# Another order for the first three units, and the last low part of the first matrix on TensorE

### What is the reference?

```python
# x: (4, 4096, 192), weight_gen: (4, 4096, 8, 7), w_in: (192, 2048), w_out: (2048, 192)
w = np.exp(weight_gen - np.max(weight_gen, axis=-1, keepdims=True))
w = w / (np.sum(w, axis=-1, keepdims=True) + 1e-09)
x_pad = np.concatenate([np.zeros((B, 6, D), dtype=np.float32), x], axis=1)
x_unf = x_pad[:, np.arange(S)[:, None] + np.arange(7)[None, :]].reshape(B, S, 7, 8, 24)
x = np.einsum('bshk,bskhg->bshg', w, x_unf).reshape(B * S, D)
h = x @ w_in
out = (h * (1.0 / (1.0 + np.exp(-h)))) @ w_out
```

### What was edited?

ScalarE does four activations of unit 0, not three, ahead of rounding the output matrix, and rounds its two parts in another order; the output matrix is loaded by one queue in four transfers with a semaphore each. TensorE makes the low parts 6 and 7 of the first matrix and ScalarE takes them, where VectorE made them in one subtraction. VectorE subtracts two chunks at a time in the first two units. In unit 2 TensorE splits the first pair's high part and does both leftover pairs of unit 1 ahead of its low part. The rounding and splitting of x, the convolution steps and the taking of the first output stand at other places in units 0 to 2. The warm-up products are six, not eight.

```diff
-    LOW_PIECE = PIECES - 1
-    WARM_PRODUCTS = 8
+    WARM_PRODUCTS = 6
...
-            bank = (h_bank[0], h_bank[1], *out_a, *out_b)[k]
+            bank = (h_bank[0], h_bank[1], *out_a, *out_b, *out_a)[k]
...
-            load_w_out(sp, 0)
-
-            sp.wait_ge(early_low_rem_moved[0], MOVES)
+
+            sp.wait_ge(first_low_ready, 2)
+            load_w_out(0)
+            load_w_out(1)
...
             for unit in range(EARLY):
...
-                if unit == 0:
-                    load_w_out(pool, 1)
...
                 pe.wait_ge(lows_taken, TOGETHER)
+                for k in range(TOGETHER, CHUNK_PAIRS):
+                    make_low(k)
                 clear_banks(out_b)
                 for p in then:
                     whole_pair(p)
 
-                pe.wait_ge(w_in_split, 1)
+                pe.wait_ge(lows_taken, CHUNK_PAIRS)
                 pe.wait_ge(g_high_ready, 4)
...
-                high_part(unit, 0, half, n, moved, free=CH if n is RIGHT else None)
-                if unit < EARLY:
+                free = CH if n is RIGHT else None
+                if unit == 1:
+                    high_part(unit, 0, half, n, moved, free)
                     second_pair(before_unit, before_t, 6, before_n, last_part=before_last)
-                low_part(unit, 0, half, n, moved)
-                if unit >= EARLY:
+                    low_part(unit, 0, half, n, moved)
+                    first_pair(unit, 1, half, n, moved)
+                    second_pair(before_unit, before_t, 7, before_n, last_part=before_last)
+                elif unit == 2:
+                    high_part(unit, 0, half, n, moved, slots=slice(0, 1))
                     second_pair(before_unit, before_t, 6, before_n, last_part=before_last)
-                first_pair(unit, 1, half, n, moved)
-                second_pair(before_unit, before_t, 7, before_n, last_part=before_last)
+                    high_part(unit, 0, half, n, moved, slots=slice(1, SLOTS))
+                    second_pair(before_unit, before_t, 7, before_n, last_part=before_last)
+                    low_part(unit, 0, half, n, moved)
+                    first_pair(unit, 1, half, n, moved)
+                else:
+                    first_pair(unit, 0, half, n, moved)
+                    second_pair(before_unit, before_t, 6, before_n, last_part=before_last)
+                    first_pair(unit, 1, half, n, moved)
+                    second_pair(before_unit, before_t, 7, before_n, last_part=before_last)
...
             def round_out(n):
-                act.wait_ge(w_out_loaded[n], 32)
+                act.wait_ge(w_out_main_loaded[n], 16)
+                nc.scalar.activation(out_half(w_out_high, n), out_half(w_out_raw, n), ACT.Copy).then_inc(w_out_rounded, 1)
+
+            def round_out_rem(n):
+                act.wait_ge(w_out_rem_loaded[n], 16)
                 nc.scalar.activation(out_half(w_out_rem, n).rearrange("p r c (q d) -> p r (c q) d", q=Q)[:, :, :, 0:DR],
                                      out_half(w_out_rem_raw, n).rearrange("p r c (q d) -> p r (c q) d", q=Q),
                                      ACT.Copy).then_inc(w_out_rem_rounded, 1)
-                nc.scalar.activation(out_half(w_out_high, n), out_half(w_out_raw, n), ACT.Copy).then_inc(w_out_rounded, 1)
...
             round_in(0)
             round_in(1)
             take_low(0)
             take_low(1)
-            round_in(2)
             round_first_x(X_MAIN)
             round_first_x(X_REM)
+            round_in(2)
             take_low(2)
             take_low(3)
             act.wait_ge(softmax_steps, 2)
             nc.scalar.activation(gen_exp[:, first:], gen_exp[:, first:], ACT.Exp).then_inc(exp_ready, 1)
+            nc.scalar.activation(warm_silu[:, :], sign_cols[:, :], ACT.Silu)
+            round_in(3)
             take_low(4)
             take_low(5)
-            round_in(3)
-            nc.scalar.activation(warm_silu[:, :], sign_cols[:, :], ACT.Silu)
-
-            def unit_steps(unit, n, next_x=None, round_at=ROUND_X, exp=None, parts=None):
+
+            def unit_steps(unit, n, next_x=None, exp=None, parts=None):
 
 
                 for c in range(CH):
...
                         copy_parts(parts)
                     if exp is not None and c == exp[1]:
                         exponentials(exp[0])
-                    if next_x is not None and c == round_at:
+                    if next_x is not None and c == ROUND_X:
                         round_x(unit + 1, *next_x)
+
+            def unit_0():
+                for j in range(0, 4):
+                    first_hidden(j)
+                round_out(0)
+                round_out_rem(0)
+                take_low(6)
+                first_hidden(4)
+                take_low(7)
+                for j in range(5, 7):
+                    first_hidden(j)
+                round_out(1)
+                for j in range(7, 12):
+                    first_hidden(j)
+                round_x_part(1, 0, RIGHT, X_MAIN)
+                round_out_rem(1)
+                round_x_part(1, 0, RIGHT, X_REM)
+                for j in range(12, 16):
+                    first_hidden(j)
+
+            def unit_1():
+                for j in range(0, 12):
+                    hidden(1, j, RIGHT)
+                round_x_part(2, 1, WHOLE, X_MAIN)
+                round_x_part(2, 1, WHOLE, X_REM)
+                for j in range(12, 16):
+                    hidden(1, j, RIGHT)
+                exponentials(1)
+                copy_parts(0)
+
+            def unit_2():
+                for j in range(0, 14):
+                    hidden(2, j, WHOLE)
+                round_x_part(3, 0, WHOLE, X_MAIN)
+                hidden(2, 14, WHOLE)
+                round_x_part(3, 0, WHOLE, X_REM)
+                hidden(2, 15, WHOLE)
...
+            def split_two(done, at, n):
+
+                dve.wait_ge(g_high_ready, done)
+                two = slice(at, at + 2)
+                nc.vector.tensor_tensor(g_low[:, two, n], g_full[:, two, n], g_high[:, two, n].bitcast(F32), ALU.subtract
+                                        ).then_inc(g_low_ready, 2)
+
+            def split_first_pair(j):
+                split_two(j + 2, *initial_place(j))
+
+            def split_pair(unit, c, n):
+                split_two(unit * CH + (c + 2), c % G_RING, n)
...
                 conv_wide(WIDE, 0, RIGHT, 0)
                 conv_wide(WIDE, 0, RIGHT, 1)
-                split_in(LOW_PIECE)
-                for op_no in FIRST_CONV_BEFORE:
-                    conv_wide(WIDE, 0, RIGHT, op_no)
...
+                split_first_pair(0)
+                conv_wide(WIDE, 0, RIGHT, 2)
+                split_first_pair(2)
+                conv_wide(WIDE, 0, RIGHT, 3)
+                split_out_rem(0)
+                split_out(0)
+                split_first_pair(4)
+                conv_wide(WIDE, 0, RIGHT, 4)
+                split_first_pair(6)
+                turn_x(1, RIGHT, 2 * WIDE)
+                split_first_pair(8)
+                split_out(1)
+                split_out_rem(1)
+                split_x_part(1, 0, RIGHT, X_MAIN)
+                split_first_pair(10)
+                split_x_part(1, 0, RIGHT, X_REM)
+                split_first_pair(12)
+                split_first_pair(14)
+                dve.wait_ge(x_loaded[1], 16)
+                dve.wait_ge(x_turned_ready, 2 * 2)
+                next_wide(0)
+                next_wide(1)
+                next_wide(2)
+                next_wide(3)
 
             def unit_1():
...
+                split_pair(1, 0, RIGHT)
+                next_wide(4)
+                split_pair(1, 2, RIGHT)
+                next_wide(5)
+                next_wide(6)
+                split_pair(1, 4, RIGHT)
+                split_pair(1, 6, RIGHT)
+                next_wide(7)
+                next_wide(8)
+                next_wide(9)
+                turn_x(2, WHOLE, FIRST_STEPS)
+                split_pair(1, 8, RIGHT)
+                split_pair(1, 10, RIGHT)
+                split_pair(1, 12, RIGHT)
+                split_x_part(2, 1, WHOLE, X_MAIN)
+                split_x_part(2, 1, WHOLE, X_REM)
+                softmax_max(1)
+                softmax_shift(1)
+                split_pair(1, 14, RIGHT)
+                take_out(0)
+                turn_out(0, 0, None)
+
+            def unit_2():
...
+                softmax_sum(1)
+                softmax_scale(1)
...
+                conv_op(3, 0, WHOLE, 11, X_FIRST + 16, 2 * SOFTMAX)
+                conv_op(3, 0, WHOLE, 12, X_FIRST + 16, 2 * SOFTMAX)
+                turn_x(3, WHOLE)
+                split_hidden(2, 11, WHOLE)
+                split_hidden(2, 12, WHOLE)
+                dve.wait_ge(x_turned_ready, 4 * 2)
+                conv_op(4, 1, WHOLE, 0, 32, 2 * SOFTMAX)
+                split_x_part(3, 0, WHOLE, X_MAIN)
+                split_hidden(2, 13, WHOLE)
+                conv_op(4, 1, WHOLE, 1, 32, 2 * SOFTMAX)
```

(107 more changed lines are left out.)

### What does the profiler show before the change?

How to read it: one execution, slowest core, us unless ns; L and a number is a source line. 1 busy time by engine, 2 the same in 40 slices (tenths; PEclk the granted TensorE clock), 3 DMA queues, 4 the chain that set the end, 5 groups by cost and what they waited for, 6 DMA issues and landing times.

```text
span 1133.5 us, 24997 instructions
## 1 busy us (share of the span) xinstructions
PE 1119.1 (99%) x10066; PEld 928.9 (82%) x10066; DVE 908.9 (80%) x1343; ACT 661.1 (58%) x1254; POOL 16.0 (1%) x34
## 2 busy tenths in 40 slices
PE   7999999999999999999999999999999999999998
PEld 5988888888888888888888888888888888888886
DVE  8989878887788877878878788887888778788753
ACT  6556556565665656556565565646656565565553
POOL 4100000000000000000000000000000000000000
PEclk9999999999999999999999999999999999999999
DMA  5312122211122211122211222121222112221010
GB/s 176 97 50 71 53 65 71 80 55 59 46 63 79 71 47 49 55 79 71 75 39 52 65 71 79 50 63 39 71 79 71 42 52 57 79 71 43 24 52 15
DMA packets 34982, 71.61 MB, mean 63 GB/s; under 512 B 6240, under 2 KB 10448, under 8 KB 34896
## 3 DMA queue, kind: packets, MB, share of 16 engines
q1 hardware_dynamic: 33152, 66.98, 20.2%
q0 software_dynamic: 1120, 2.66, 0.9%
q10 hardware_dynamic: 624, 0.62, 0.2%
HBM read 24.10 MB, written 12.58 MB: 32 GB/s over the span
## 4 chain that ended last, share of the span: by engine, by line
PE 94%; DVE 2%; DMA 2%; ACT 1%; SPq 0%; ACTq 0%; issue 0%; POOL 0%
PE h_bank L446 15%; PE h_bank L423 15%; PE h_bank L425 15%; PE out_a L460 10%; PE out_a L464 10%; PE out_b L475 10%; PE out_a L462 10%; PE out_b L473 10%; DMA w_out_rem_raw<-in_w_out_rem 1%; DMA w_in_raw<-in_w_in_rem 0%; DVE terms L849 0%; DVE g_low L891 0%; DMA x_low<-x_low 0%; DMA x_high<-x_high 0%; DVE conv L854 0%
## 5 line engine op out<-in xcount | busy, mean ns | idle before, releaser
L639 ACT ACTIVATE g_full<-h_bank 128x512 f32<-128x512 f32 (+1 forms) x512 | 304.8, 595 | 439.1 <-PE h_bank L446 439.1
L891 DVE TENSOR_TENSOR g_low<-g_full,g_high 128x512 fp32r<-128x512 f32 (+1 forms) x512 | 345.4, 676 | 211.1 <-ACT g_high L640 210.9
L640 ACT ACTIVATE g_high<-h_bank 128x512 fp32r<-128x512 f32 (+1 forms) x512 | 306.7, 599 | 0.0
L423 PE MATMUL h_bank<-x_high,w_in_high 64*128 64x512 f32 (+1 forms) x1536 | 296.2, 383 | 0.7 <-DMA x_high<-x_high 0.7
L425 PE MATMUL h_bank<-x_high,w_in_low 64*128 64x512 f32 (+1 forms) x1536 | 296.1, 383 | 0.0
L446 PE MATMUL h_bank<-x_low,w_in_high 64*128 64x512 f32 (+1 forms) x1536 | 214.0, 383 | 0.6 <-DMA x_low<-x_low 0.6
L460 PE MATMUL out_a<-g_high,w_out_high 64*128 64x512 f32 (+1 forms) x1056 | 203.1, 380 | 0.9 <-DVE sum_a L897 0.8
L462 PE MATMUL out_a<-g_high,w_out_low 64*128 64x512 f32 (+1 forms) x1056 | 202.9, 380 | 0.0
L464 PE MATMUL out_a<-g_low,w_out_high 64*128 64x512 f32 (+1 forms) x1056 | 202.9, 380 | 0.0
L473 PE MATMUL out_b<-g_high,w_out_rem 64*128 64x512 f32 (+1 forms) x1056 | 202.4, 380 | 0.0
L475 PE MATMUL out_b<-g_low,w_out_rem 64*128 64x512 f32 (+1 forms) x1056 | 202.4, 380 | 0.0
(11 more groups left out here) (101 smaller groups left out, 488.4 us busy)
## 6 DMA issues: line engine op xcount, KB each, us to landing
x_win<-in_x_lanes SPq DMA_DIRECT2D x31, 528.0 KB, 3.7
x_high<-x_high SPq DMA_DIRECT2D x124, 128.0 KB, 2.9
x_low<-x_low SPq DMA_DIRECT2D x120, 128.0 KB, 3.0
out_lanes<-rows_out SPq DMA_DIRECT2D x31, 384.0 KB, 2.3
gen<-in_gen_lanes SPq DMA_DIRECT2D x15, 224.0 KB, 3.6
w_in_raw<-in_w_in_main POOLq DMA_DIRECT2D x8, 64.0 KB, 3.9
x_high<-x_high SPq DMA_DIRECT2D x8, 64.0 KB, 2.4
x_low<-x_low POOLq DMA_DIRECT2D x8, 64.0 KB, 2.4
```

Source lines behind the costliest of these rows:

```text
L423: nc.tensor.matmul(h[r], w_in_high[rows, slot, cols], xh[rows, x_slot, n], start=slot == 0, stop=False)
L639: nc.scalar.activation(g_full[:, c % G_RING, n], h, ACT.Silu)
L640: nc.scalar.activation(g_high[:, c % G_RING, n], h, ACT.Silu).then_inc(g_high_ready, 1)
L891: nc.vector.tensor_tensor(g_low[:, s, n], g_full[:, s, n], g_high[:, s, n].bitcast(F32), ALU.subtract).then_inc(g_low_ready, 1)
```

### How long did it take before?

| | |
|---|---|
| time, median of 3 runs | 1135.39 us (1135.09 to 1135.47) |
| profiled execution: its own time / its span | 1135.59 us / 1133.5 us |
| TensorE matmul busy (share of the span) | 1119.1 us (99%) |
| VectorE / ScalarE busy | 908.9 us (80%) / 661.1 us (58%) |
| granted TensorE clock, whole span | 0.998 |
| granted TensorE clock, 20 to 30 us / 30 to 40 us | 0.83 / 1.00 |
| TensorE busy in 20 to 30 us / 50 to 60 us / 60 to 70 us | 7.34 / 9.33 / 9.20 us |
| TensorE busy in 200 to 1100 us | 900.00 us |

### What was expected?

TensorE was taken to bound the kernel. Late data of 3.8 us plus 0.6 for the clock, less 3.7 saved, gave +0.7 us: 1136.0 us forecast, between 1132.0 and 1138.8.

### What happened to the run time?

New time over old: 1.0022, so close to no change.

The changed kernel took 1138.21 us (median of 17 runs), the kernel before 1135.62 us beside it (17 runs): ratio 1.0022 with a 95% interval of 1.0015 to 1.0028. That is 2.6 us more. The profiled execution has a span of 1136.1 us against 1133.5, also 2.6 more, so its trace shows the difference whole.

A forecast was written before the change was run, and what follows sets the result against it.

The forecast's parts named there:

- The gain ahead of unit 3: TensorE's waits in the first 110 us, beyond the start-up: 3.7 us saved together, with the clock lost behind the first wait.
- its terms, 2.5, 0.8 and 0.5: Savings: 2.5 us at the first unit's restart (0.8 plus clock 1.7), 0.8 on the first output, half a microsecond elsewhere.
- TensorE's restart: First unit, last two pairs: they wait for the new low parts until 24.3 us, where they restarted at 25.16.
- the wait for the first output: TensorE's 0.8 us wait should go, as VectorE takes the first output earlier.
- the half microsecond counted: Remaining TensorE waits in the first 110 us: half a microsecond of them should go.
- The loss in unit 3: Start of the fourth unit: x's remainder, rounded behind the third unit's fifteenth activation, lands late; TensorE loses 3.8 us.
- 93.9 and 96.3 were foreseen: Fourth unit's x: remainder lands at 93.9 us, wanted at 91.55; the low part's moves end near 96.3.
- The clock: A clock drop at the fourth unit's late data, at even odds, adds 0.6 us on average.
- No change to speak of: Whole kernel: +0.7 us; within 0.2% with chance 0.47, faster 0.26, slower 0.27.
- The way named for the slow side: Both gaps drop the clock, 1.7 us each, and the time is 1138.2 us; slower had chance 0.27.

### Why was the prediction right about the mechanism, and 2 us short?

The main cause of the outcome (1138.21 against 1135.62 us) is that the change rounds and splits the x of unit 3 too late for TensorE. ScalarE rounds its remainder only behind the fifteenth activation of unit 2, which itself waits for TensorE; the partition copies then land at 90.06 and 92.64 us, where TensorE was ready from 87.9 us on. With that late rounding alone the kernel before took 6.2 us more (1142.20 against 1136.03). With the rounding and the splitting put back early in the changed kernel the time was that of the kernel before (1135.48 against 1136.03).

- The gain ahead of unit 3. The prediction summed 3.7 us (its terms, 2.5, 0.8 and 0.5, give 3.8); the trace shows 3.65 (unit 3 starts at 86.99 instead of 90.64 us). The part in unit 0 held: TensorE's restart was foreseen near 24.3 us and stands at 24.37, the clock of that stretch went from 0.83 to 1.00, and unit 1 starts 2.25 us earlier (2.5 foreseen). Behind it the agreement is luck in part: the wait for the first output went, as foreseen, but a wait of 1.6 us on ScalarE in unit 2 came instead, which was not foreseen, and the smaller losses of units 1 and 2 shrank by more than the half microsecond counted.
- The loss in unit 3. It was put at 3.8 us of late data; the trace shows 3.83, in a first pair that takes 4.18 us more with its slow last step. The arithmetic was right: activation, rounding, two issues of 0.6 us and 2.9 us of flight (from the issue at about 87.1 to 90.06 us). With the late rounding alone in the kernel before, the copies let TensorE go on at 93.94 and 96.55 us, where 93.9 and 96.3 were foreseen. Gain and loss could be added because the rounding stands behind an activation that waits for TensorE: that activation came at 84.92 instead of 88.57 us, 3.65 earlier, like TensorE itself.
- The clock. This is the term that was mis-sized. The prediction put a drop at even odds and 0.6 us on average, so 1.2 if it came. Behind the first wait the granted clock was 0.50, that is 1.2 of the 2.4 GHz, from about 90.7 to 97.5 us; ten steps took 4.26 us instead of 2.27, 1.99 us lost, and the last step of the first pair 0.35 more: 2.34 in all. The mean granted clock over the span was 0.996 to 0.998 in all 17 executions of the changed kernel, so the drop came each time as far as that mean shows it; with the rounding put back early it was 0.999 or 1.000 in seven of ten. With the measured terms the sum is 3.83 + 2.34 - 3.65 = +2.52 us, which is the 2.6 measured.
- The verdict. "No change to speak of" was likeliest, at 1136.0 us; the time fell 2.2 us above that, inside the range, and at +0.22% just over the edge of the band. The way named for the slow side, a clock drop, is the one that came, as one drop from about 90.7 us to 97.5 and not one at each gap. That its time, 1138.2 us, is the measured one to the digit is luck: two drops of 1.7 us in place of the 0.6 give 3.8 + 3.4 - 3.7 = +3.5 us, 1138.9.

What the prediction did not ask is why x is late, beyond the order of ScalarE's calls. With the early rounding TensorE still starts unit 3 3.47 us ahead and loses 3.06 us of that in its first pair, since VectorE works almost without a pause from 65.64 to 83.75 us before x is turned. With its 13 convolution steps for unit 3 halved as well, and its rounding on ScalarE two more activation pairs earlier to follow that, the wait was gone and the time was 1132.29 us against 1135.46. So the change had two faults: an order that cost 6.2 us in the kernel before, and a gain of 3.65 us nearly all of which VectorE's load would have swallowed in any case, because x was turned hardly earlier (its second half begins at 83.47 against 83.70 us). That is why putting the order right in the changed kernel brought 2.7 us back and not 6.

### What carries over to other kernels?

When an engine is made to arrive earlier, compute for its next inputs when they land by the new order, and give the producers the same head start; a saved wait that the producers do not follow comes back at a later hand-over (here, with the rounding put back, 3.5 us ahead became 0.4 within one pair of chunks). Place work that starts a chain of small transfers (here rounding, eight issues of 0.6 us and about 3 us of flight) ahead of work that waits for the engine to be fed, and count a wait on TensorE with the slow clock that may follow it: here 3.8 us of late data cost 6.2.

### What was not expected of the hardware?

- Waits of about the same length were followed by a slow clock in some executions and not in others. In the changed kernel the clock fell to 0.50 at about 90.7 us, 0.6 us behind a wait of 2.0 us and ahead of the second one, of 0.6. With the early rounding two waits of 1.1 us each left it at 1.00 in the profiled execution. With the leftover second products first in unit 3, where TensorE waits 2.2 us until 102.63 us, five executions with a granted clock of 0.999 or more took 1135.0 to 1135.6 us, and five at 0.998 took 1136.6 to 1137.4: one kernel, two times 1.5 us apart. Only an execution of the faster five has a trace, so that the clock of the others fell behind that wait is likely but not shown.
- The 1.6 us wait on ScalarE in unit 2 of the changed kernel is for the most part a table load (the instruction ACT_TABLE_LOAD, which stands here between exponentials and Silu) that no longer hides. In the kernel before it ran from 57.52 us for 1.28, and ScalarE then still waited 1.43 us for TensorE. Timeline of the kernel after:

```profile
56.49 0.60 ACT L652 ACTIVATE part_a<-out_a 128x512 f32<-128x512 f32 x1 [1.63 <-PE out_a L455]
56.98 0.59 ACT L654 ACTIVATE part_b<-out_b 128x512 f32<-128x512 f32 x1
57.59 1.28 ACT L646 ACT_TABLE_LOAD   x1
58.88 0.60 ACT L646 ACTIVATE g_full<-h_bank 128x512 f32<-128x512 f32 x1
```

  ScalarE has gone from exponentials back to Silu, and the load stands behind the copies of the output, directly ahead of the activations that TensorE waits for; 1.63 us of ScalarE's own waiting lie just in front of them. The Trainium skill (ScalarE: Activation LUTs, section What ACT_TABLE_LOAD costs) gives 1283 ns for the load itself; this trace agrees with 1.28 us. Whether an activation with Silu placed in that earlier gap would hide it was not tried.
